# Two-layer gated product: every product on 64 of the 128 rows, two beside each other

**Profiler page.** How to read it: one execution, slowest core, us unless ns; L and a number is a source line. 1 busy time by engine, 2 the same in 40 slices (tenths; PEclk the granted TensorE clock), 3 DMA queues, 4 the chain that set the end, 5 groups by cost and what they waited for, 6 DMA issues and landing times.

```text
span 1178.6 us, 18343 instructions
## 1 busy us (share of the span) xinstructions
PE 1170.9 (99%) x5192; PEld 902.2 (77%) x5192; DVE 794.6 (67%) x1277; ACT 890.9 (76%) x1653; POOL 812.6 (69%) x579
## 2 busy tenths in 40 slices
PE   9999999999999999999999999999999999999998
PEld 7777777777777777777777777777777777777776
DVE  7866766766666667667676676676676766766665
ACT  5977777877877878778778777787787777877875
POOL 7796687666786667876668866678766688666710
PEclk9999999999999999999999999999999999999999
DMA  8522222211222212222112222122221122221020
GB/s 174 63 49 55 33 58 58 53 38 27 56 58 53 54 31 36 58 58 53 36 26 58 58 53 47 37 37 58 58 53 36 26 58 58 53 45 35 18 50 14
DMA packets 276178, 58.30 MB, mean 49 GB/s; under 512 B 263552, under 2 KB 265600, under 8 KB 276032
## 3 DMA queue, kind: packets, MB, share of 16 engines
q1 hardware_dynamic: 269776, 57.18, 25.0%
q10 hardware_dynamic: 6384, 0.90, 0.6%
HBM read 24.62 MB, written 12.58 MB: 32 GB/s over the span
## 4 chain that ended last, share of the span: by engine, by line
PE 97%; ACT 1%; SPq 1%; DMA 0%; DVE 0%; issue 0%
PE slot L981 42%; PE acc L1032 30%; PE acc L1020 21%; PE slot L1002 4%; DMA in_main<-in_moe_w_in 0%; ACT half_relu L650 0%; SPq L309 0%; ACT gate_high L661 0%; SPq L315 0%; DVE gate_low L795 0%; ACT square L656 0%; SPq L295 0%; SPq L288 0%; DVE rest_turn L834 0%; DVE taps_all L845 0%
## 5 line engine op out<-in xcount | busy, mean ns | idle before, releaser
L789 DVE SCALAR_TENSOR_TENSOR slot<-slot,square 128x512 f32<-128x512 f32 x512 | 357.9, 699 | 319.0 <-ACT square L656 319.0
L650 ACT ACTIVATE half_relu<-slot 128x512 f32<-128x512 f32 x512 | 302.7, 591 | 205.1 <-PE slot L1002 179.0
L795 DVE TENSOR_TENSOR gate_low<-slot,gate_high 128x512 fp32r<-128x512 f32 x512 | 349.2, 682 | 16.5 <-ACT gate_high L661 13.6
L656 ACT ACTIVATE square<-half_relu 128x512 f32<-128x512 f32 x512 | 324.2, 633 | 16.4
L1032 PE MATMUL acc<-gate_high,out_w_main 128*128 128x512 f32 x1024 | 319.6, 393 | 0.0
L661 ACT ACTIVATE gate_high<-slot 128x512 fp32r<-128x512 f32 x512 | 298.6, 583 | 21.7 <-DVE slot L789 21.5
L436 POOL TENSOR_TENSOR taps_all<-x_in,tap_w 128x768 f32<-128x768 f32 x188 | 289.5, 1549 | 0.0
L1032 PEld LDWEIGHTS acc<-gate_high,out_w_main 128*128 128x128 f32 x1024 | 192.3, 188 | 69.5 <-DVE taps_all L845 0.3
L464 POOL TENSOR_TENSOR conv<-conv,taps_all 128x768 f32<-128x768 f32 x120 | 222.3, 1852 | 0.0
L1020 PE MATMUL acc<-gate_high,out_w_side 128*128 128x512 f32 x512 | 205.4, 401 | 1.1 <-DVE gate_low L795 0.7
L1020 PE MATMUL acc<-gate_low,out_w_side 128*64 128x512 f32 x512 | 203.2, 397 | 0.0
(11 more groups left out here) (88 smaller groups left out, 951.1 us busy)
## 6 DMA issues: line engine op xcount, KB each, us to landing
x_in<-in_x SPq DMA_DIRECT2D x122, 132.0 KB, 3.0
out<-taps_all SPq DMA_DIRECT2D x189, 64.0 KB, 1.8
xt_rest<-rest_turn SPq DMA_DIRECT2D x30, 256.0 KB, 2.5
xt_side<-rest_turn SPq DMA_DIRECT2D x60, 128.0 KB, 2.8
taps_all<-taps_all SPq DMA_DIRECT2D x31, 128.0 KB, 2.2
gen_in<-in_weight_gen SPq DMA_DIRECT2D x122, 28.0 KB, 2.0
out_raw<-in_moe_w_out SPq DMA_DIRECT2D x4, 384.0 KB, 5.9
in_side_low<-in_rest_low SPq DMA_DIRECT2D x2, 512.0 KB, 8.7
```

Of the source, the lines that this page charges most:

```text
L650: nc.scalar.activation(half_relu[n % 2][:], tile_slot(n)[:], ACT.Relu, scale=0.5, bias=0.5).then_inc(relu_done, 1)
L656: nc.scalar.activation(square[n % 2][:], half_relu[n % 2][:], ACT.Square).then_inc(square_done, 1)
L789: nc.vector.scalar_tensor_tensor(h[:], h[:], 1.0, square[n % 2][:], ALU.max, ALU.min).then_inc(gate_done, 1)
L795: nc.vector.tensor_tensor(gate_low[GATE_AT[n]][:], tile_slot(n)[:], gate_high[GATE_AT[n]][:].bitcast(F32), ALU.subtract).then_inc(gate_low ...
```

**Old kernel.**

- median of three runs: 1180.29 us
- the profiled execution, its own time: 1180.45 us
- its span in the trace: 1178.6 us
- TensorE matmul busy: 1170.9 us (99%), 5192 instructions
- ScalarE, VectorE, POOL busy: 76%, 67%, 69%
- weight loads busy: 77%
- DMA engines, mean: about a quarter

**Computes.**

```
h = x @ w_in                                   # 192 -> 2048
g = where(h >= 1, h, where(h <= -1, 0, (h + 1)**2 / 4))
return g @ w_out                               # 2048 -> 192
```

**Modification.** All products of both layers are taken on 64 rows. An even hidden tile uses rows 0 to 63 and an odd one rows 64 to 127. The stationary weights are laid out for that: `in_high` and `in_low` hold the even tiles' weights on the lower rows and the odd tiles' on the upper, in three parts of 64 features. The tokens must then be on both halves: `xt_swap_high` and `xt_swap_low` are `xt_high` and `xt_low` with their halves exchanged, `xt_side_high` and `xt_side_low` hold the 64 other features twice. SP makes them with eight DMAs per group. A hidden tile is nine 64-row products. The second layer of a tile is split by rows: ten products on the lower rows for two tiles, then ten on the upper ones.

With it go: 4 hidden slots in place of 6 and two accumulators of each kind in place of one; 8 gate buffers; a lag of 2 pairs of tiles; `sides` and its switch of the rows fall away; the first pair's order on ScalarE (relu(n), gate_top(n-1), squared(n)) holds everywhere; on VectorE gate_rest(n-1) always stands ahead of gate(n), and the turns stand at fixed tiles. The core of the diff:

```diff
-SLOTS = 6
+SLOTS = 4
+GATES = 8
-WARM_PRODUCTS = (9, 4)
-WARM_PAIRS = 11
+WARM_PRODUCTS = (16, 4)
-LAG = 4
+LAG = 2
+OUT_TURNS_AT = (5, 6)
+MAX_AT, MAIN_AT, SUM_AT, REST_AT = 1, 9, 10, 11
+FIRST_TILES = 4
+FIRST_UNITS = (0, 1, 2, 3, 4, 6, 7, 5, 8)
...
+            def copy_turned(pair, b):
+                copy_high(pair, b)
+                copy_side(sp, pair, b, side_high_copied, xt_side_high, 0)
+                copy_low(pair, b)
+                copy_side(sp, pair, b, side_low_copied, xt_side_low, 1)
...
             def body(pair):
                 for b in range(2):
                     if not is_last(pair):
                         reload(pair + 1, b)
-                    if b == 0 and is_first(pair):
-                        copy_side_weights()
-                    else:
+                    first = b == 0 and is_first(pair)
+                    if not first:
                         fold_copy(*before(pair, b))
-                    if has_next(pair, b) and not (b == 0 and is_first(pair)):
-                        copy_rest(*after(pair, b))
-                    if not (b == 0 and is_first(pair)):
+                        store_main(*before(pair, b))
+                    if has_next(pair, b):
+                        copy_turned(*after(pair, b))
+                    if not first:
                         store_rest(*before(pair, b))
-                        store_main(*before(pair, b))
...
+            products = ((in_high, 0, xt_high), (in_low, 0, xt_high), (in_high, 0, xt_low),
+                        (in_high, 1, xt_swap_high), (in_low, 1, xt_swap_high), (in_high, 1, xt_swap_low),
+                        (in_high, 2, xt_side_high), (in_low, 2, xt_side_high), (in_high, 2, xt_side_low))
+            def hidden_unit(pair, b, n, j):
+                first, rows, at = b == 0 and is_first(pair), (LOWER, UPPER)[n % 2], n // 2 * P
+                if j == 0:
+                    wait(pe, gate_low_done, pair, 2 * NT, NT * b + n - SLOTS + 1)
...
+                if n == 0 and j == 3:
+                    wait(pe, swap_high_copied, pair, 64, 32 * (b + 1))
+                if n == 0 and j == 5:
+                    wait(pe, swap_low_copied, pair, 64, 32 * (b + 1))
+                if n == 0 and j == 6:
+                    wait(pe, side_high_copied, pair, 64, 32 * (b + 1))
+                if n == 0 and j == 8:
+                    wait(pe, side_low_copied, pair, 64, 32 * (b + 1))
...
+            def out_unit(pair, b, k, side, i):
+                rows, turn = (LOWER, UPPER)[side], 2 * k + side
+                if i < OUT_MAINS:
+                    n, j = 2 * k + i // 3, i % 3
+                    if i % 3 == 0 and side == 0:
+                        outputs_ready(pair, b, n)
+                    if i == 0 and turn == 0:
+                        wait(pe, out_main_turned, pair, 2, b - 1)
+                    elif i == 0:
+                        wait(pe, main_side_done, pair, 2 * SIDES, SIDES * b + turn)
...
             warm(WARM_PRODUCTS[0])
-            pe.wait_ge(warm_set, 1)
-            for i in range(WARM_PAIRS):
-                for rows, to in ((slice(0, SIDE), slot[0]), (slice(SIDE, P), slot[1])):
-                    nc.tensor.matmul(to[:], warm_rows[rows, 0:P], warm_rows[rows, :], start=True, stop=True)
...
-            for n in range(2):
-                hidden_products(0, 0, n, (0, 1), opens=True, closes=False)
-            for n in range(2):
-                hidden_products(0, 0, n, (3, 4, 2), opens=False, closes=True)
+            for j in FIRST_UNITS:
+                for n in range(FIRST_TILES):
+                    hidden_unit(0, 0, n, j)
+            for j in range(UNITS):
+                for n in (FIRST_TILES, FIRST_TILES + 1):
+                    hidden_unit(0, 0, n, j)
+            for i in range(OUT_UNITS):
+                out_unit(0, 0, 0, 0, i)
...
+            for i in range(OUT_UNITS):
+                out_unit(PAIRS - 1, 1, NP - LAG - 1, 1, i)
+            for n in range(NT - 2 * LAG, NT - 2):
+                last_rest(n)
+                last_main(n)
+            last_rest(NT - 2)
+            last_rest(NT - 1)
+            last_main(NT - 2)
+            last_main(NT - 1)
```

More of the change, by code:

```diff
@@ L324, in store, with wait_xt_low, copy_side @@
                               ).then_inc(main_stored if q < QUADS else rest_stored, 16)
+        def wait_xt_low(eng, pair, b):
+            if b == 0 and is_first(pair):
+                eng.wait_ge(first_xt_low_done, 2)
+            else:
+                wait(eng, xt_low_done, pair, 2, b)
+        def copy_side(eng, pair, b, copied, to, half):
+            wait(eng, rest_turned, pair, 2, b + 1)
+            for rows in (LOWER, UPPER):
+                eng.dma_start(to[b][rows, :].bitcast(F32), rest_turn[half:P:2, :]).then_inc(copied, 16)
         @block.sync
@@ L704, in out_high @@
                 ins.then_inc(out_high_done, 1)
+            for side in range(2):
+                load_part(act, 1, 0, side)
             for half in range(EARLY_IN):
-                in_high(half)
+                in_high_part(half)
             first_main_high(0)
@@ L828, in turn_rest @@
                 wait_rest_low(dve, pair, b)
[L829 to L833 removed]
+                for copied in (side_high_copied, side_low_copied):
+                    wait(dve, copied, pair, 64, 32 * b)
                 nc.vector.transpose(by_step(rest_turn[:]), rest_parts[:].bitcast(F32)
@@ L1011, in outputs_ready @@
                     pe.wait_ge(out_low_done, n // CT + 1)
-                if n == 0:
-                    wait(pe, out_rest_turned, pair, 2, b)
-            def rest_outputs(pair, b, n):
-                both, low = out_w_side[:, n, :, :].rearrange("p a d -> p (a d)"), out_w_side[:, n, 0, :]
-                order = ((acc_rest[:], both, gate_high), (acc_rest[0:SIDE, :], low, gate_low))
-                for j, (dst, stationary, gate) in enumerate(order if n < NT - 1 else reversed(order)):
-                    ins = nc.tensor.matmul(dst, stationary, gate[GATE_AT[n]][:], start=(n == 0 and j == 0),
-                                           stop=(n == NT - 1 and j == 1))
-                if n == NT - 1:
-                    ins.then_inc(rest_acc_done, 1)
@@ L1025, in main_outputs @@
-            def main_outputs(pair, b, n):
-                if n == 0:
-                    wait(pe, out_main_turned, pair, 2, b)
-                for j in range(3):
-                    stationary = out_w_main[:, n, 1 if j == 1 else 0, :]
-                    moving = (gate_low if j == 2 else gate_high)[GATE_AT[n]]
-                    ins = nc.tensor.matmul(acc_main[:], stationary, moving[:], start=(n == 0 and j == 0),
-                                           stop=(n == NT - 1 and j == 2))
-                if n == NT - 1:
-                    ins.then_inc(main_acc_done, 1)
@@ L1086, in body @@
             def body(pair):
                 for b in range(2):
-                    for n in range(NT):
-                        if not (b == 0 and is_first(pair) and n < 2):
-                            hidden(pair, b, n)
-                        for tiles in SIDE_TILES:
-                            if n == tiles[2] and not is_first(pair):
-                                sides(pair, b, tiles)
-                        if n >= LAG:
-                            outputs(pair, b, n - LAG)
-                        elif not (b == 0 and is_first(pair)):
-                            outputs(*before(pair, b), NT + n - LAG)
```

441 lines of the change are left out of this document (213 added, 228 removed).

**Predicted.** TensorE's steps bound the kernel: start 89.5 plus 30 groups x 34.96 = 1048.8 gives 1138.3; with the end, span 1150.5; execution time 1.85 above span and 0.16 above median, so 1152 us. Case range 1142 to 1163, overall 1138 to 1206.

**Effect.** Change in run time: -1.5%.

| | before | after |
|---|---|---|
| median | 1180.14 us (4 runs) | 1162.18 us (4 runs, 1160.25 to 1163.13) |
| ratio, 95% interval | | 0.9845 (0.9828 to 0.9862) |
| profiled execution, its own time | 1180.45 | 1161.55 |
| its span | 1178.6 | 1159.8 |

The change makes the kernel 1.5% faster, where the prediction has 1152 us. The loop is better than forecast, the first two groups (0 and 1) are much worse.

What follows compares the result with a forecast made beforehand.

Steps and rivals of the forecast that it cites:

- The products and their pace: TensorE takes 4874 steps instead of 4940, at 0.230 us each; a steady group takes 34.96 us against 36.07.
- Rival 1: TensorE's pairs go at 0.235 us per step: 24 us more, 1176; chance 11%.
- The interruptions: Each entry to and exit from 64 rows costs TensorE 0.40 us together; 60 of them (24 us) go away.
- The narrow product: On TensorE, a product with 64 columns of weights next to ones with 128 costs at most 0.01 us.
- Rival 5: A narrow product drains both TensorE halves, 0.40 us each time: 410 us more, 1560; chance 3%.
- Issue: TensorE's instructions per us double, 76 for 19 steps in 4.37 us, about 52 ns each; costed at nothing.
- Rival 4: Instruction issue binds from 54 ns per instruction or wait; at 57 ns the time is 1260 us; chance 6%.
- rival 6: The TensorE halves fall apart because their operands differ: twice the steps, about 2250 us; chance 2%.
- The gate as cover: ScalarE and VectorE's ring, 2.06 us per tile and 34.4 per group, stays hidden under TensorE's 34.96, only 0.6 deep.
- Rival 3: The ScalarE and VectorE ring sets the time: with 8% on every pass 2.22 us per tile, 1211; chance 11%.
- The copies: SP's eight copies per group land before the next group wants them: cost nothing, margin about 1 us.
- rival 2: The copies land late, half a us per group: 15 us more, 1167; chance 8%.
- The start: First hidden product stays at about 16 us; late copies and gate filling cost 8.2 us together (4 to 12).

Runs made afterwards that it cites:

- experiment 4: The kernel before the change, with the fifth first-layer product taken whole for every tile and no 64-row pairs in the loop: 1194.49 us, ratio 1.0122.
- Experiment 7: Experiment 1's kernel, with the same products issued one half after the other from the second pair on, except a group's first two tiles: 1785.43 us.
- experiment 6: Experiment 1's kernel, with a one-operand 128x128 VectorE transpose added between gate_rest(n-1) and gate(n) from the second pair on: 1189.45 us, ratio 1.0075.
- Experiment 8: Experiment 1's kernel, with VectorE's turn of the rest in the second group behind gate 10 in place of gate 12: 1149.94 us, ratio 0.9746.
- Experiment 1: Also called split_loads: the changed kernel, with each load of first-layer weights cut into one DMA per quarter of the features: 1153.55 us, ratio 0.9780.

**Why the prediction was right, and where it was not.**

The direction and the mechanism hold, and the size lies 1 us inside the given range (1142 to 1163), but that is luck in part. Two terms of the sum were mis-sized and partly cancel: without the loop's gain over the forecast the start alone would have put the time at about 1169. In the profiled execution, forecast span 1150.5, measured 1159.8:

| term | forecast | measured | difference |
|---|---|---|---|
| start of group 2 | 89.5 | 106.2 | +16.7 |
| group 2 (37.0) and the 29 behind it, to the last hidden product | 1048.8 | 1041.5 | -7.3 |
| from there to the end | 12.2 | 12.1 | -0.1 |

**The products and their pace.** 9772 matmuls with two beside each other, as forecast. The new step takes 0.2278 us and not 0.230, below even the 0.229 of the likeliest case: the 0.230 came from nine distances between rows of two decimals, and over whole groups the step of before was 0.2287 (experiment 4). A steady group is 34.61 to 34.64 where 34.96 was forecast, 9.6 us less over 29 groups; group 2, with its waits, took 37.02 and gives 2.1 back. Rival 1 (0.235) is out.

**The interruptions.** They cost 0.43 each and not 0.40 (experiment 4), and they are gone.

**The narrow product.** Neither half drains: 7 ns, as small as the at most 0.01 us that the prediction read before. Rival 5 is out. By TensorEngine Tiling in the Trainium skill, section Key Properties, a change of the tiling mode drains the engine; a product with 64 columns of weights among ones with 128 doesn't. No run shows whether it changes the mode at all.

**Issue.** 76 instructions and their waits went through in 4.33 us, 57 ns each on average. Rival 4 is out.

**The halves** run beside each other with different operands; rival 6 is out. Experiment 7 shows that it needs the alternating order, which the change has.

**The gate as cover.** Right that it holds, wrong in its depth. The 2.06 of the first pair contains VectorE's sums. Where ScalarE has a backlog, after, its squares follow each other at 1.96:

```profile
612.95 0.62 ACT L681 ACTIVATE square<-half_relu 128x512 f32<-128x512 f32 x1
...
614.91 0.62 ACT L681 ACTIVATE square<-half_relu 128x512 f32<-128x512 f32 x1
```

The group has 2 us of cover and not 0.6, and experiment 6 shows the point where it ends. Rival 3 would have needed 0.12 us more per tile; nothing in the loop brings it. The waits are as forecast, relu for TensorE; the wait of gate_low for gate_high is inside the ring:

```profile
ACT half_relu L675 <- PE slot L988: 175.0, 322, 3.2
ACT gate_high L686 <- DVE slot L804: 60.7, 128, 0.8
```

**The copies.** In the steady groups nothing waits for them, as forecast, so rival 2 doesn't hold. But its mechanism occurs in the first groups, because the first pair has the turn of the rest after tile 12 and not 11, which the prediction read past. Experiment 8 shows it for group 2; for group 1 it was not tried. TensorE in the changed kernel, group 2; group 1 has the same two waits at 71.48 and 73.27 us:

```profile
108.71 0.49 PE L988 MATMUL slot<-xt_swap_low,in_high 64*128 64x512 f32 x1 [1.21 <-DMA xt_swap_low<-xt_low]
...
110.29 0.50 PE L988 MATMUL slot<-xt_side_low,in_high 64*128 64x512 f32 x1 [0.62 <-DMA xt_side_low<-rest_turn]
```

**The start is the step that failed.** "The first hidden product stays at about 16 us" was wrong: it came at 25.8. The prediction took the loads of the weights as unchanged and looked at the landing of the copies alone. The diff changes the source of each load, and with it its speed, and ScalarE's in-order queue passes that on to `xt_high`; the same happens at 43.9 us with the relu of tile 3. Group 1 starts at 69.7, where the step's numbers make 54.6 (16 + 8.2 + 132 x 0.23). Experiment 1 gives 9.7 us of the 15.1 to the form of the loads. The other 5.4 are the low clock (1.0 so far, "lower for a while after the gap" stood in the range only), the copies and the gate's filling. How they split stays open: with the clock held at 1.0 group 1 started 0.8 us earlier, its first product 3.7 us later. The last 1.6 of the table's 16.7 are group 1 itself, 36.5 us with its two waits where 35.0 was forecast. The 12 us at the slow end of the start's range were too few.

**What to carry to other kernels.**

When a diff rearranges how an operand is stored, price its load again, before anything that uses it: see whether the outermost dimension of both sides still spreads the DMA, and whose in-order queue stands behind it. A change of the pace is worth (steps) x (difference), and three decimals of a period count more than any guess about contention: take it over as many distances as the trace has. Before relying on a cover, measure the covering ring where it has a backlog, not where it waits for others.

**What was not expected of the hardware.**

- A VectorE instruction of 128x128 with two SBUF operands took 0.25 to 1.9 us, depending on POOL's instruction beside it; one with a single operand 0.30 throughout. In a ring that rules the time this made 1426 us out of 1189.
- Products of one half wait for each other, and TensorE brings the other half's forward by some three products only (1785 against 1154 us).
- In split_loads two waits (1.17 and 0.57 us) in a full loop were followed by 3.4 us at the lower clock level, and the group cost 3.9 us more than a steady one. In the changed kernel the same waits (1.21 and 0.62) left the clock at 1.0 and cost 2.4.
